# Two tiles of P times V at once in an attention and expert kernel, and the low parts of one expert's weights moved

### What does this kernel compute?

```python
def _attn_ref(q, k, v, tau):                      # 4 batches, 8 heads, 576 rows, 64 columns
    scale = 1.0 / np.sqrt(q.shape[-1])
    scores = scale * np.matmul(q, k.transpose(0, 1, 3, 2))
    thresh = np.max(scores, axis=-1, keepdims=True) - tau
    scores = np.where(scores >= thresh, scores, -1000000000.0)
    scores = scores - np.max(scores, axis=-1, keepdims=True)
    attn = np.exp(scores)
    attn = attn / (np.sum(attn, axis=-1, keepdims=True) + 1e-09)
    return np.matmul(attn, v).astype(np.float32)

# x = attention output, 2304 x 512
# _moe_ref: logits = x @ w_gate + log1p(exp(x @ w_noise)) * noise; the two largest of 8, softmax of the two;
#           out[token] += weight * (relu(x @ w1[e]) @ w2[e])      with w1 512 x 1024, w2 1024 x 512
# _moe2_ref: elu(x @ w_in) @ w_out                                with w_in 512 x 2048, w_out 2048 x 512
```

### Which lines change?

The product of P and V is issued at every odd tile for the two tiles t - 3 and t - 2. Its ten chunks go alternately to the two halves: the first tile's tail to the first half, the second tile's tail to the second half, five chunks to each. The results stand in columns 0 to 127 and 256 to 383 of bank 7, the tail of an odd tile between them. At odd tiles ScalarE evicts all three (384 columns), at even tiles only the tail (128 columns). P transposed gets three buffers in place of two; the transposes back and the router come one and two tiles later. ScalarE's loop over the middle batches is written out. During attention only the first expert's eight weight chunks are split into low parts (the high parts of both are still loaded); the second expert's eight follow after the last scatters, into memory that attention had used.

```diff
-    PRE = NB * 4
+    PRE = NB * 2
...
-        pt = sb("pt", [P, 2, KB, P], F32, a)
-        ot = sb("ot", [P, NT + 2, P], F32, a)
+        pt = sb("pt", [P, 3, KB, P], F32, a)
+        ot = sb("ot", [P, 3, 3, P], F32, a)
+        tail_even = sb("tail_even", [P, 2, P], F32, a)
...
         def back_at(t):
-            h, m = divmod(t - 3, NT)
+            h, m = divmod(t - 4, NT)
...
-        X_AT = 7
+        X_AT = 9
...
-                if h % 2 == 0:
+                if h % 4 == 0:
+                    lo = b * 2 + h // 4
                     pool.wait_ge(w_hi_ld[0], 16 * (c + 1))
-                    pool.wait_ge(w_raw_ld[(h // 2) % 2], CREDIT + 16 * (b * 2 + h // 4 + 1))
-                    split_chunk(c, (h // 2) % 2, col)
+                    pool.wait_ge(w_raw_ld[lo % 2], CREDIT + 16 * (lo // 2 + 1))
+                    split_chunk(lo, lo % 2, bass.ds(lo * CH, CH))
...
+            pool.wait_ge(sm["o_done"], CREDIT + 3 * H * NB)
+            pool.wait_ge(w_hi_ld[0], 16 * 2 * NCH)
+            low_parts(1, 1)
             pool.wait_ge(sm["tab_done"], CREDIT + 4)
...
+                    g = b * TILES + t
+                    act.wait_ge(sm["pt_done"], CREDIT + g + 1)
+                    if g > 2:
+                        act.wait_ge(sm["pv_done"], CREDIT + (g - 1 if g % 2 else g - 2))
+                    if g > 2 and g % 2:
+                        copy(ot[:, ((g - 3) // 2) % 3, :, :], ps[:, O_BANK, 0:3 * P].rearrange("p (a r) -> p a r", a=3), "ev_done")
                     else:
-                        copy(ot[:, tail_of(t), :], ps[:, O_BANK, P:2 * P], "ev_done")
-                    copy(pt[:, t % 2, :, 0:r], ps[:, T_BANK, :].rearrange("p (k r) -> p k r", k=KB)[:, :, 0:r], "ev_done")
+                        copy(tail_of(g), ps[:, O_BANK, P:2 * P], "ev_done")
+                    copy(pt[:, g % 3, :, 0:r], ps[:, T_BANK, :].rearrange("p (k r) -> p k r", k=KB)[:, :, 0:r], "ev_done")
...
-                    pe.wait_ge(sm["ev_done"], CREDIT + 2 * (b * TILES + t + 1) + (1 if t + 1 < TILES else 0))
-                    bank = T_BANK if t == TILES - 1 and not more else O_BANK
-                    halves = [ps[DH * a:DH * (a + 1), bank, 0:r] for a in range(2)]
-                    for k, a in ((0, 0), (2, 1), (1, 0), (3, 1)):
-                        pe.matmul(halves[a], v_sb[:, h % 2, k, :], pt[:, t % 2, k, 0:r], start=(k % 2 == 0), stop=(k == 3))
-                    pe.matmul(halves[0], v_sb[:, h % 2, KB, :], ot[:, tail_of(t), 0:r], start=False,
-                              stop=True).then_inc(sm["pv_done"], 1)
+                    g = b * TILES + t
+                    tiles = []
+                    for i in range(2):
+                        h, j = divmod(t + i, NT)
+                        if j == 0:
+                            pe.wait_ge(v_loaded[h % 2], CREDIT + 16 * (b * (H // 2) + h // 2 + 1))
+                        tiles.append((v_sb[:, h % 2, :, :], pt[:, (g + i) % 3, :, :], rows_of(j), 2 * i * P))
+
+                    pe.wait_ge(sm["ev_done"], CREDIT + 2 * (g + 2) + (1 if g + 2 < NB * TILES else 0))
+
+                    def chunk(i, k, half, start, stop):
+                        v, p, r, at = tiles[i]
+                        return pe.matmul(ps[DH * half:DH * (half + 1), O_BANK, at:at + r], v[:, k, :],
+                                         p[:, k, 0:r] if k < KB else tail_of(g + i)[:, 0:r], start=start, stop=stop)
+
+                    chunk(0, 0, 0, True, False)
+                    chunk(0, 2, 1, True, False)
+                    chunk(0, 1, 0, False, False)
+                    chunk(0, 3, 1, False, True)
+                    chunk(0, KB, 0, False, True)
+                    chunk(1, KB, 1, True, False)
+                    chunk(1, 0, 0, True, False)
+                    chunk(1, 2, 1, False, False)
+                    chunk(1, 1, 0, False, True)
+                    chunk(1, 3, 1, False, True).then_inc(sm["pv_done"], 2)
...
-                    if t > 1 or route:
-                        times_v(t - 2)
+                    if t % 2 and (t > 2 or route):
+                        times_v(t - 3)
                     transpose(t)
...
                 if not more:
+                    pe.wait_ge(sm["mask_done"], CREDIT + NB * TILES)
+                    for j in range(2, NT):
+                        back(ps[:, 3, (j - 2) * DH:(j - 1) * DH], H - 2, j)
                     times_v(TILES - 2)
-                    pe.wait_ge(sm["mask_done"], CREDIT + NB * TILES)
-                    back(ps[:, 3, 0:DH], H - 2, NT - 1)
-                    times_v(TILES - 1)
-                    pe.wait_ge(sm["ot_last"], CREDIT + 2)
-                    pe.wait_ge(sm["ot_last"], CREDIT + 2)
+                    pe.wait_ge(sm["ot_last"], CREDIT + 1)
+                    pe.wait_ge(sm["ot_last"], CREDIT + 1)
```

More of the change, by code:

```diff
@@ L61, in build_program @@
     UNITS = 2 * FC
-    PRE = NB * 4
+    PRE = NB * 2
+    assert PRE == NCH
     COMB_AT = [7, 10, 13]
@@ L81, in build_program @@
         w_hi = sb("w_hi", [P, SLOTS * WCOLS], F32R)
-        w_lo = sb("w_lo", [P, SLOTS * WCOLS], F32R)
         w_raw = sb("w_raw", [P, 2, CH], F32)
@@ L115, in build_program @@
         a = ExitStack()
+        sb("w_lo_first", [P, WCOLS], F32R, a)
         q_raw = sb("q_raw", [DH, S], F32, a)
@@ L121, in build_program @@
         v_sb = sb("v_sb", [P, 2, KB + 1, DH], F32, a)
+        pt = sb("pt", [P, 3, KB, P], F32, a)
+        ot = sb("ot", [P, 3, 3, P], F32, a)
+        tail_even = sb("tail_even", [P, 2, P], F32, a)
+        fold = sb("fold", [P, DH], F32, a)
         e_sb = sb("e_sb", [P, 2, S], F32, a)
         p_sb = sb("p_sb", [P, 2, NT * P], F32, a)
-        pt = sb("pt", [P, 2, KB, P], F32, a)
-        ot = sb("ot", [P, NT + 2, P], F32, a)
-        fold = sb("fold", [P, DH], F32, a)
         x_rows = [sb(f"x_rows{i}", [P, NT, D], F32, a) for i in range(2)]
@@ L164, in build_program @@
         a.close()
+        w_lo = sb("w_lo", [P, SLOTS * WCOLS], F32R)
         m = ExitStack()
@@ L215, in build_program, with turned, tail_of @@
         SUM_AT = P + 2 * NE
[L217 to L221, removed]
+        def turned(g):
+            return ot[:, (g // 2) % 3, 0 if g % 2 == 0 else 2, :]
+        def tail_of(g):
+            return tail_even[:, (g // 2) % 2, :] if g % 2 == 0 else ot[:, ((g - 3) // 2) % 3, 1, :]
         def back_at(t):
-            h, m = divmod(t - 3, NT)
+            h, m = divmod(t - 4, NT)
             return (h - 1, range(2 * m, min(2 * m + 2, NT))) if m < 3 else None
-        X_AT = 7
+        X_AT = 9
         GATE_AT = X_AT + 4
@@ L279, in load_heads @@
                     sp.dma_start(k_raw[:, :], k2[bass.ds(n, 1), :, :]).then_inc(sm["raw_loaded"], 16)
-                    if h % 2 == 0:
[L281 to L284, removed]
+                    if h % 4 == 0:
+                        c = b * 2 + h // 4
+                        sp.wait_ge(sm["chunk_lo"], CREDIT + b * 2 + max(h // 4 - 1, 0))
+                        sp.dma_start(w_raw[:, h // 4, :], chunks[bass.ds(c, 1), :, :])\
+                          .then_inc(w_raw_ld[h // 4], 16)
                     if h > 0 or stage:
@@ L416, in _, with low_parts @@
             scatter(x_rows[(NB - 1) % 2], 0, 2 * NT, idx_last)
+            def low_parts(e, par):
+                for i in range(NCH):
+                    pool.wait_ge(w_raw_ld[i % 2], CREDIT + 16 * (e * (NCH // 2) + i // 2 + 1))
+                    split_chunk(e * NCH + i, i % 2, slice((par * NCH + i) * CH, (par * NCH + i + 1) * CH))
             def weight_set(e, par):
@@ L424, in weight_set @@
                 pool.wait_ge(w_hi_ld[1], 32 * (e - 1))
[L425 to L430, removed]
+                low_parts(e, par)
+            pool.wait_ge(sm["o_done"], CREDIT + 3 * H * NB)
+            pool.wait_ge(w_hi_ld[0], 16 * 2 * NCH)
+            low_parts(1, 1)
             pool.wait_ge(sm["tab_done"], CREDIT + 4)
@@ L498, in evict @@
                     r = rows_of(j)
-                    act.wait_ge(sm["pt_done"], CREDIT + b * TILES + t + 1)
-                    if t > 1 or route:
[L502 to L505, removed]
-                    else:
-                        copy(ot[:, tail_of(t), :], ps[:, O_BANK, P:2 * P], "ev_done")
-                    copy(pt[:, t % 2, :, 0:r], ps[:, T_BANK, :].rearrange("p (k r) -> p k r", k=KB)[:, :, 0:r], "ev_done")
+                    g = b * TILES + t
[4 more added lines that the diff above has]
+                        copy(ot[:, ((g - 3) // 2) % 3, :, :], ps[:, O_BANK, 0:3 * P].rearrange("p (a r) -> p a r", a=3), "ev_done")
+                    else:
+                        copy(tail_of(g), ps[:, O_BANK, P:2 * P], "ev_done")
+                    copy(pt[:, g % 3, :, 0:r], ps[:, T_BANK, :].rearrange("p (k r) -> p k r", k=KB)[:, :, 0:r], "ev_done")
                 if not route:
@@ L521, in _ @@
             batch(0, False, True)
[L522 to L528, removed]
+            for b in range(1, NB):
+                batch(b, True, b < NB - 1)
```

(9 more changed lines are left out.)

### Where does the old version spend its time?

One profiled execution on the slowest core, in us unless ns is written; L12 is line 12 of the kernel. 1 busy time (PEld: TensorE's weight loads), 2 busy tenths in 40 slices (PEclk: granted clock), 3 DMA queues, 4 the chain that ended last, 5 costly groups with the idle time before them and its releaser, 6 DMA issues.

```text
span 1466.1 us, 25552 instructions
## 1 busy us (share of the span) xinstructions
PE 1367.1 (93%) x8296; PEld 1162.9 (79%) x8297; DVE 616.4 (42%) x1471; ACT 538.4 (37%) x1026; POOL 417.8 (28%) x368
## 2 busy tenths in 40 slices
PE   6999899889882899999999999998689999999999
PEld 5878778778772788888888888887579998999898
DVE  5877877887854111111111111111464434343432
ACT  4666666666551222222222222222122232222222
POOL 5443364364332004150432505220541010101000
PEclk9999999999985899999999999999799999999999
DMA  6545355454423216464463755531622010101000
GB/s 188 156 128 157 112 172 160 125 177 144 127 70 124 71 37 228 129 228 157 157 208 109 240 175 163 190 125 37 206 87 65 0 64 0 64 0 64 0 22 22
DMA packets 67531, 171.88 MB, mean 117 GB/s; under 512 B 9232, under 2 KB 13456, under 8 KB 67472
## 3 DMA queue, kind: packets, MB, share of 16 engines
q0 software_dynamic: 25792, 79.70, 17.0%
q1 hardware_dynamic: 27856, 66.23, 14.1%
q10 hardware_dynamic: 13824, 25.17, 5.3%
HBM read 143.51 MB, written 27.53 MB: 117 GB/s over the span
## 4 chain that ended last, share of the span: by engine, by line
PE 87%; DVE 5%; DMA 3%; POOL 2%; issue 2%; ACT 1%; ACTq 1%; POOLq 0%; DVEq 0%; SPq 0%
PE ps L1011 6%; PE ps L1086 6%; PE ps L1088 6%; PE ps L1087 6%; PE ps L1097 5%; PE ps L1099 5%; PE ps L1098 5%; PE ps L1026 5%; PE ps L1164 4%; PE ps L1163 4%; PE ps L1162 4%; PE ps L1146 4%; PE ps L1148 4%; PE ps L1147 4%; PE ps L1002 3%; PE ps L1003 2%
## 5 line engine op out<-in xcount | busy, mean ns | idle before, releaser
L428 POOL TENSOR_TENSOR w_lo<-w_raw,w_hi 128x1024 fp32r<-128x1024 f32 x64 | 153.3, 2403 | 148.6 <-DMA w_hi<-chunks 110.5
L868 DVE TENSOR_TENSOR ht_lo<-ps,ht_hi 128x512 fp32r<-128x512 f32 x86 | 55.4, 686 | 259.5 <-ACT ht_hi L468 259.5
L731 DVE TENSOR_REDUCE row_max<-ps 128x1 f32<-128x576 f32 x160 | 120.6, 754 | 85.8 <-PE ps L1003 83.5
L493 ACT ACTIVATE e_sb<-ps,stat,exp_scale 128x576 f32<-128x576 f32 x160 | 133.9, 837 | 27.0 <-DVE stat L742 26.8
L1086 PE MATMUL ps<-w_hi,xb_hi 128*128 x344 | 140.6, 409 | 2.5 <-DVE xb_lo L862 2.5
L1097 PE MATMUL ps<-w_hi,ht_hi 128*128 x344 | 139.6, 406 | 2.5 <-DVE ht_lo L868 2.5
L1087 PE MATMUL ps<-w_lo,xb_hi 128*128 x344 | 136.8, 398 | 0.0
L1088 PE MATMUL ps<-w_hi,xb_lo 128*128 x344 | 136.6, 397 | 0.0
L1099 PE MATMUL ps<-w_hi,ht_lo 128*128 x344 | 135.9, 395 | 0.0
L1098 PE MATMUL ps<-w_lo,ht_hi 128*128 x344 | 135.8, 395 | 0.0
L1146 PE MATMUL ps<-xt_hi,w_hi 128*128 (+1 forms) x384 | 132.4, 345 | 3.3 <-DVE xt_lo L901 1.7
(11 more groups left out here) (178 smaller groups left out, 2601.6 us busy)
## 6 DMA issues: line engine op xcount, KB each, us to landing
w_raw<-chunks SPq DMA_DIRECT2D x80, 512.0 KB, 3.6
w_hi<-chunks POOLq DMA_DIRECT2D x16, 2048.0 KB, 12.0
xb<-x_routed ACTq DMA_DIRECT2D x45, 256.0 KB, 2.8
y_routed<-y_sb ACTq DMA_DIRECT2D x43, 256.0 KB, 2.2
k_raw<-k SPq DMA_DIRECT2D x32, 288.0 KB, 3.1
q_pair<-q POOLq DMA_DIRECT2D x32, 288.0 KB, 3.8
k_hi<-k POOLq DMA_DIRECT2D x32, 288.0 KB, 4.6
w_hi<-chunks POOLq DMA_DIRECT2D x16, 512.0 KB, 6.9
```

### How long did it take before?

| | |
|---|---|
| time, median of 3 runs | 1459.73 us (1458.94 to 1460.99) |
| the profiled execution | 1467.72 us, span 1466.1 us |
| PE busy | 1367.1 us (93%) |
| DVE, ACT, POOL busy | 616.4, 538.4, 417.8 us |
| share of PE in the chain that ended last | 87% |
| granted TensorE clock, mean | 0.966 |

### Faster or slower?

New time over old: 0.9954, so close to no change.

The kernel after takes 1452.68 us (median of 8 runs, 1450.43 to 1454.94) against 1459.34 us (8 runs, 1456.5 to 1463.86) of the kernel before: 6.7 us less, ratio 0.9954, 95% interval 0.9935 to 0.9974. The forecast was 1457 us, so the direction was right and the gain was more than twice the 2.7 us forecast.

The account below looks back on a forecast made before the run. PE (TensorE) was taken to bound most of attention and the expert stage. The paired product netted nothing; 1459.7 - 4 (hidden router transposes) + 0.5 (transposes at attention's end) gave about 1457 us, range 1445 to 1470.

Parts of the forecast that it names:

- router transposes that hide in stalls: Three routed batches of attention: five router transposes of 0.25 us each hide in TensorE's stalls, near 4 us saved in all.
- added 0.5: End of attention: about 0.5 us of transposes is added.
- The product for two tiles gains nothing: Attention: saving and stall cancel, ten tiles taking 22.45 us against 22.38 before.
- the tails side by side: Product of P and V: two tiles take about 1.29 us instead of 1.60, 0.31 less per pair, 25 over 80 pairs.
- the interval with the stall: From an odd tile's transposes to the next even tile's: 1.83 us, 0.59 of it TensorE waiting for ScalarE to empty a bank.
- the interval with the product: From an even tile's transposes to the odd tile's: 1.24 + 1.29 = 2.53 us, before transposes back.
- Where VectorE bounds the router steps, nothing changes: Router steps in attention's routed batches: where VectorE is the limit, the change has no effect on time.
- The low parts cost nothing after the last scatters: Second expert's low parts, after attention: eight subtractions of 2.4 us fit in GpSimd's 84 idle us, costing nothing.
- The strongest way to the other side: Attention: ScalarE and VectorE miss a turn, stall grows 0.2 us per pair, 1472 us; slower by over 0.2% given 0.33.

### Why was the prediction right in direction and too small?

**The main cause.** The change makes the kernel 6.7 us faster (ratio 0.9954) because GpSimd splits eight weight chunks fewer while attention runs. With that part alone the kernel before took 1448.54 us against 1460.08, ratio 0.9936. With it, but with a subtraction of the same size kept on GpSimd in place of each split taken away and the transfers still gone, it took 1456.06 against 1458.36, ratio 0.9997. These two runs show that the subtractions on GpSimd are the cause. How they cost time is read from the traces: in that of before, one small VectorE step of the router in each routed batch takes 3.4 to 3.6 us where 0.16 to 0.20 is its own time, and ends with GpSimd's split of a weight chunk; TensorE then waits for the ranks' mask, 8.8 us in three batches, and after two of the three waits its granted clock is 0.50 for 3.4 us. The kernel after has neither these holds nor these waits.

**The direction was right by luck.** The sum took 4 us off for router transposes that hide in stalls, added 0.5 and put the moved splits at nothing (1459.7 - 4 + 0.5 is 1456.2, written as about 1457). The 4 us aren't seen, and what made the kernel faster is the part put at nothing.

**The product for two tiles gains nothing: right, by the steps given.** The prediction said that the tails side by side save 0.31 us per pair and that a stall between the transposes of an odd tile and those of the next even one takes it back, 22.45 us for ten tiles against 22.38. Measured were 22.51 against 22.38. Two misses offset each other in this: the interval with the stall was 1.93 us where 1.83 was put, since the transposes started 0.15 us after ScalarE's copy ended (69.82 + 0.59 = 70.41 to 70.56) and not 0.06, and the interval with the product was 2.42 us where 2.53 was put. Both halves of the sum hold by themselves: with both tails on one half of the array again, the kernel after took 1465.69 us, 13 us more; with the stall cut by letting ScalarE empty the bank of P before the other bank, it took 1434.57 us, 18 us less, and ten tiles 20.66 us. The product takes 1.24 us where 1.29 was estimated. All of the change without the product stands at 0.9937, the whole at 0.9954: the product is worth nothing, or costs up to 3 us.

**Router transposes that hide in the stalls, 4 us: not shown.** They should have made the kernel with the product faster than the one without by that much, and it isn't (1452.68 against 1449.53 us). Nor does the router's later place bring anything: alone it gave a ratio of 1.0002.

**"Where VectorE bounds the router steps, nothing changes": this step failed.** The prediction gave the move of the splits no effect there. It took the router's steps at their usual length. The table of before shows VectorE busy for 19.34 of 20 us from 280 to 300 us, and the steps in there would have shown one of 3.42 us among neighbours of 0.2. A look at single VectorE instructions in that stretch, with GpSimd's beside them, was missing.

**The low parts cost nothing after the last scatters: right, and only half of the question.** GpSimd finishes them at 497 us in the profile after and waits another 38 us for the third expert. The prediction asked what the moved work costs where it goes to, and not what it had cost where it stood. GpSimd's engine time there was free; VectorE's, which it held, was not.

**The strongest way to the other side** (ScalarE and VectorE miss a turn, 1472 us) didn't happen: the stall measured 0.64 us in a pair with nothing to hide it, against 0.59 forecast. TensorE's wait for the masked P did grow, from 5.5 to 11.3 us in the routed batches, but the time fell all the same.

**What stays open.** How the 9 to 12 us of the moved splits divide among single steps. VectorE's busy time fell by 8.6 us when the splits alone were moved and 6.2 us of that came back with subtractions in their place, so the holds add up to a little less than the time; TensorE's work at the half clock behind two of the waits may be part of the rest, up to 1.7 us for each stretch of 3.4 us (an estimate from the stretches' length), which wasn't measured by itself. And why the router's later place brings no time: in its one profile VectorE is busy for 5.6 us less and TensorE never waits for the mask in the routed batches, but that profile is of its fastest run, 1451.77 us, 6 us under the median.

### What carries over to other kernels?

When work is moved off an engine that has time to spare, look at what its instructions held up on other engines where they stood: a short instruction that takes many times its usual length and ends with another engine's is the sign. A saving on the busiest engine that comes with an uneven rhythm can be taken back by the next buffer in the loop; here the order of two copies decided over 17 to 18 us. Empty the buffer first that the busiest engine needs first.

### What did the runs show of the hardware?

- VectorE's subtraction of two 128 x 5 tiles in SBUF was held across two GpSimd instructions: it started at 284.60 us, inside the q split (284.29 to 285.70), and wasn't let through between that and the weights' split, which began at 285.66; it ended with the latter. The batch after shows the same (3.62 us from 391.66). In the batch ahead of it, the same subtraction took 0.66 us from 176.48 and ended with GpSimd's k split (175.70 + 1.42 = 177.12), though the q split followed at 177.09: there it was let through. The masking instruction, with one 128 x 576 input in PSUM and one in SBUF, kept its 0.81 us beside GpSimd's k split (283.86 us).
- Two 64-column halves of the array work side by side on chunks of different tiles as well as of one: the tails of two tiles start 0.01 us apart, and one slot more costs 0.22 us (1.46 us in place of 1.24). The Trainium skill, TensorEngine Tiling (Array Packing), section "The Solution" under "Overview", tells of independent tiles of the array; the trace agrees for two of 128 x 64.
- The spread of the runs differs between kernels: 1434.26 to 1435.68 us (4 runs) in the kernel with P's bank first, 1451.77 to 1464.91 us (10 runs) in the one with the router's place alone. The spread goes with TensorE's mean granted clock: of 39 runs of the kernel before on the two chips of the experiments, the shortest took 1450.76 us at 0.978 and the longest 1468.06 us at 0.966. At equal clock the gain of the moved splits is still there: 1452.37 and 1454.59 us at 0.970, where the kernel before took 1460.08 to 1461.87.
